# Second mixture of experts: the first layer by Strassen's seven products over 1024 tokens, the second layer with stationary weights

### What does this kernel compute?

```python
N, D, E, F = (3072, 384, 8, 1024)
def _moe2_ref(x, w_gate, w1, w2):
    logits = x @ w_gate
    P = np.exp(logits - logits.max())
    for _ in range(8):
        P /= P.sum(1, keepdims=True) + 1e-09
        P /= P.sum(0, keepdims=True) + 1e-09
        P *= N / E
    out = np.zeros((N, D), dtype=np.float32)
    for e in range(E):
        h = np.maximum(x @ w1[e], 0.0)
        out += P[:, e:e + 1] * (h @ w2[e])
    return out
```

### Which lines change?

The first two chunks of expert 0 stay as they were. Everything behind them is rewritten as 92 groups without a loop. A group is one pair of chunks (1024 tokens), one expert and two hidden tiles (256 of 1024). In the first layer, two of the three tiles of the inner dimension are multiplied by Strassen's scheme of seven products on 2 by 2 blocks (two hidden tiles, two inner tiles, two halves of 512 tokens); the third tile's four products are added to four of the seven in PSUM. That is 11 triples of matmuls with 512 columns where the direct way has 12. The combinations of W1's blocks are made by GpSimd for every group, those of the tokens by GpSimd for every pair. VectorE adds the seven products up to the four hidden tiles, out of two PSUM banks that take turns, then applies the ReLU and the share (broadcast over partitions from DRAM, into which the shares are stored once), and ScalarE and VectorE make high and low parts. In the second layer the W2 tiles are stationary and the hidden tiles move: 12 triples of 512 columns, summed over all experts of a pair in six PSUM banks. TensorE works on the second layer of the group before in between the seven products. At the end of a pair ScalarE copies the sums over `x2T`, TensorE turns them tile by tile (for the first two pairs during the next pair's first groups, for the last one at the end), and the tiles are stored as before. Several buffers of the attention and of the first mixture move so that all fits.

```diff
+            GROUPS = [(p, e, k) for p in range(PAIRS) for e in range(1 if p == 0 else 0, E) for k in range(KT)]
+            NG = len(GROUPS)
+            PRODUCTS = [[(0, 0)], [(2, 1), (4, 2)], [(7, 3)], [(8, 4), (5, 9)], [(3, 5), (5, 6)], [(6, 7)], [(9, 8), (4, 9)]]
+            NM = len(PRODUCTS)
+            X_PARTS = [(0, 3), (3, 5), (5, 7), (7, 8), (8, 10)]
+            X_PART_OF = [1, 1, 2, 5, 3, 4, 5]
+            X_PART_FREE = [2, 4, 5, 6, 7]
+            X_MIXES = [3, 5, 5]
+            HIDDEN = [(0, 0), (1, 0), (1, 1), (0, 1)]
+            BETWEEN = [[2], [4], [6], [8], [10], [11], [12]]
+            BETWEEN_TURNS = [[2], [4, 5, 6], [7], [8], [10], [11], [12]]
+            ring_ps, y_ps = banks[0:2], [banks[2:5], banks[5:8]]
...
+            def pair_before(g):
+                p, first = GROUPS[g][0], first_of(GROUPS[g][0])
+                return p - 1 if p > 0 and 1 <= g - first <= PT // 2 else None
+            def tiles_turned(g):
+                return [2 * (g - first_of(GROUPS[g][0])) - 2 + i for i in range(2)] if pair_before(g) is not None else []
...
+                        source = share_dram[e:e + 1, 2 * NT * p:2 * NT * (p + 1)]
+                        sp.dma_start(share[:, n % 2], bass.AP(source.tensor, source.offset, [[0, P], [1, 2 * NT]])).then_inc(share_loaded[n % 2], 16)
...
+                    def hidden_product(g, j):
+                        p = GROUPS[g][0]
+                        if j == 0:
+                            pe.wait_ge(w1s_lo_done, 2 * (g + 1))
+                            if g == 0:
+                                pe.wait_ge(share_copied, 1)
+                                pe.wait_ge(h_lo4, 2 * FT)
+                                pe.wait_ge(cols_read, SINKHORNS)
+                        pe.wait_ge(xs_lo_done, len(X_PARTS) * p + X_PART_OF[j])
+                        turned = tiles_turned(g)
+                        if j < 2:
+                            need(pe, summed, NM * (g - 1) + 6 + j)
+                        elif j < 4 and turned:
+                            pe.wait_ge(row_kept, PT * pair_before(g) + turned[j - 2] + 1)
+                        elif j == 2:
+                            pe.wait_ge(m1_kept, g + 1)
+                        else:
+                            pe.wait_ge(summed, NM * g + j - 2)
+                        hi, lo = w1s_hi[g % 2], w1s_lo[g % 2]
+                        products(ring_ps[(NM * g + j) % 2][:],
+                                 [((hi[:, a], lo[:, a]), (xs_hi[:, b], xs_lo[:, b])) for a, b in PRODUCTS[j]], True, True)\
+                            .then_inc(product_done, 1)
...
+                    def y_triple(g, n):
+                        p, first = GROUPS[g][0], g == first_of(GROUPS[g][0])
+                        i, d = n // DT, n % DT
+                        a, t = HIDDEN[i]
+                        if d == 0:
+                            if i == 0:
+                                pe.wait_ge(w2s_lo_done, g + 1)
+                            pe.wait_ge(hs_lo_done, 4 * g + i + 1)
+                        if first and g == 0 and n == 0:
+                            pe.wait_ge(row_summed, QT)
+                        elif first and i in (0, 2) and g > 0:
+                            pe.wait_ge(y_kept, 2 * DT * (p - 1) + DT * t + d + 1)
+                        cols = slice(d * P, (d + 1) * P)
+                        slot = g % 2
+                        begins = first and i in (0, 2)
+                        ends = g == last_of(p) and i in (1, 3)
+                        done = products(y_ps[t][d][:], [((w2s_hi[slot][:, a, cols], w2s_lo[slot][:, a, cols]),
+                                                         (hs_hi[slot][:, i], hs_lo[slot][:, i]))], begins, ends)
+                        if d == DT - 1:
+                            done.then_inc(hs_used, 1)
...
+                    def turn_row(g, i):
+                        p, j, bank = pair_before(g), tiles_turned(g)[i], ring_ps[(NM * g + i) % 2]
+                        pe.wait_ge(y_kept, 2 * DT * (p + 1) if j >= QT else 2 * DT * p + DT)
+                        if i == 0:
+                            pe.wait_ge(m1_kept, g + 1)
+                        else:
+                            pe.wait_ge(summed, NM * g + 1)
+                        first = tokens_of(p, 0).start + j * P
+                        for d in range(DT):
+                            last = nc.tensor.transpose(bank[:, d * P:(d + 1) * P], x2T[:, d, first:first + P], ident[:])
+                        last.then_inc(row_turned, 1)
...
+                        between = BETWEEN_TURNS if g < NG and tiles_turned(g) else BETWEEN
+                        n = 0
+                        for j in range(NM):
+                            if g < NG:
+                                hidden_product(g, j)
+                            for stop in between[j]:
+                                if g > 0:
+                                    for n in range(n, stop):
+                                        y_triple(g - 1, n)
+                                n = stop
+                                if len(between[j]) == 3 and stop < between[j][-1]:
+                                    turn_row(g, between[j].index(stop))
...
+                    p = PAIRS - 1
+                    for j in range(PT):
+                        pe.wait_ge(y_kept, 2 * DT * (p + 1) if j >= QT else 2 * DT * p + DT)
+                        if j < 2:
+                            pe.wait_ge(summed, NM * NG)
+                        bank = ring_ps[j] if j < 2 else (y_ps[0] + y_ps[1])[j - 2]
+                        first = tokens_of(p, 0).start + j * P
+                        for d in range(DT):
+                            last = nc.tensor.transpose(bank[:, d * P:(d + 1) * P], x2T[:, d, first:first + P], ident[:])
+                        last.then_inc(row_turned, 1)
...
+                    def keep_m1(g):
+                        act.wait_ge(product_done, NM * g + 1)
+                        need(act, summed, NM * (g - 1) + 2)
+                        nc.scalar.activation(m1[:], ring_ps[NM * g % 2][:], ACT.Copy).then_inc(m1_kept, 1)
+                    def hs_high(g, i):
+                        act.wait_ge(shared, 4 * g + i + 1)
+                        need(act, hs_used, 4 * (g - 1))
+                        nc.scalar.activation(hs_hi[g % 2][:, i], (c11, c21, u3, u2)[i][:], ACT.Copy).then_inc(hs_hi_done, 1)
...
+                    def keep_y(p, t):
+                        act.wait_ge(hs_used, 4 * last_of(p) + 2 * t + 2)
+                        for d in range(DT):
+                            nc.scalar.activation(x2T[:, d, tokens_of(p, t)], y_ps[t][d][:], ACT.Copy).then_inc(y_kept, 1)
...
+                    def plus(g, j, n, out, kept):
+                        dve.wait_ge(product_done, NM * g + j + 1)
+                        tt(out[:], ring_ps[(NM * g + j) % 2][:], kept[:], ALU.add).then_inc(summed, 1)
+                        return NM * g + n
+                    def share_of(g, i, n):
+                        a, t = HIDDEN[i]
+                        row = (c11, c21, u3, u2)[i]
+                        dve.wait_ge(summed, n)
+                        if i == 0:
+                            dve.wait_ge(share_loaded[g // KT % 2], 16 * (g // KT // 2 + 1))
+                        stt(row[:], row[:], 0.0, share[:, g // KT % 2, t * NT:(t + 1) * NT], ALU.max, ALU.mult).then_inc(shared, 1)
+                    def hs_low(g, i):
+                        dve.wait_ge(hs_hi_done, 4 * g + i + 1)
+                        tt(hs_lo[g % 2][:, i], (c11, c21, u3, u2)[i][:], hs_hi[g % 2][:, i].bitcast(F32), ALU.subtract).then_inc(hs_lo_done, 1)
...
+                    def tail(g):
+                        if g < 0:
                             return
-
-                        if not isinstance(e, int):
-
-                            dve.wait_ge(row_summed, QT * (i - G) + 1)
-                            dve.wait_ge(rows_weighted, QT)
-                        for j in range(QT):
-                            dve.wait_ge(rows_ready, QT * i + j + 1)
-                            row = sums[:, g * QT + j, :]
-                            share = weight[:].rearrange("p e t -> p (e t)")[:, bass.ds(e * T + g * QT + j, 1)]
-                            if isinstance(e, int):
-                                nc.vector.tensor_scalar(row, out_ps[j][:, 0:DM], share, None, ALU.mult).then_inc(row_summed, 1)
-                            else:
-                                nc.vector.scalar_tensor_tensor(row, out_ps[j][:, 0:DM], share, row, ALU.mult, ALU.add).then_inc(row_summed, 1)
-
-                    chunks(dve, lambda e: None, body)
+                        dve.wait_ge(summed, NM * g + 6)
+                        n = plus(g, 6, 7, u2, u2)
+                        hs_low(g, 2)
+                        share_of(g, 3, n)
+                    def group(g):
+                        p = GROUPS[g][0]
+                        ends = g == last_of(p) and p < PAIRS - 1
```

(159 more changed lines are left out.)

332 lines of the change are left out of this document (239 added, 93 removed).

### What did one profiled run look like?

The page is one execution under the profiler, slowest core; times in us unless marked ns, Lnnn a source line. Parts: engine busy times, 40 slices in busy tenths (PEclk is TensorE's granted clock), DMA queues, the critical chain, the costliest instruction groups (busy, mean ns, idle before and its releaser), DMA issues.

```text
span 2106.1 us, 31456 instructions
## 1 busy us (share of the span) xinstructions
PE 2051.0 (97%) x12398; PEld 1871.4 (89%) x12398; DVE 840.3 (40%) x1710; ACT 520.7 (25%) x915; POOL 362.3 (17%) x396
## 2 busy tenths in 40 slices
PE   9984999999999999999999999999999999999998
PEld 7983888899989989899998999989999899998997
DVE  7767878742532322323223232232323223232232
ACT  4541232334221311222122122121311222122121
POOL 9732112275000300020011003000300030012101
PEclk9995999999999999999999999999999999999999
DMA  8721223233000100010000001000100010000000
GB/s 282 236 89 73 102 76 110 72 143 120 1 0 0 60 0 0 0 60 0 0 25 35 0 0 39 21 0 0 60 0 0 0 60 0 0 0 15 29 16 30
DMA packets 18943, 92.33 MB, mean 44 GB/s; under 512 B 3136, under 2 KB 6336, under 8 KB 14784
## 3 DMA queue, kind: packets, MB, share of 16 engines
q1 hardware_dynamic: 13504, 56.85, 7.7%
q0 software_dynamic: 5376, 34.61, 4.5%
HBM read 82.01 MB, written 9.44 MB: 43 GB/s over the span
## 4 chain that ended last, share of the span: by engine, by line
PE 87%; DVE 4%; issue 1%; POOL 0%; DMA 0%; ACT 0%; DVEq 0%; POOLq 0%
PE bank L722 84%; PE bank L819 2%; PE bank L769 1%; PE bank L839 1%; DVE reached L1188 0%; DMA x_in<-x_dram,home 0%; DVE w_lo L1116 0%; DVE slot L1085 0%; PE bank L825 0%; PE bank L762 0%; DVE choice L165 0%; DVE w_lo L1121 0%; POOL x_in L1437 0%; DVE best L145 0%; DVE moved L1206 0%
## 5 line engine op out<-in xcount | busy, mean ns | idle before, releaser
L722 PE MATMUL bank<-x_hi,w_hi 128*128 128x512 f32 (+1 forms) x1344 | 521.7, 388 | 3.0 <-DVE h_lo L1070 3.0
L722 PE MATMUL bank<-x_hi,w_lo 128*128 128x512 f32 (+1 forms) x1344 | 515.7, 384 | 0.0
L722 PE MATMUL bank<-x_lo,w_hi 128*128 128x512 f32 (+1 forms) x1344 | 515.6, 384 | 0.0
L722 PE MATMUL bank<-w_hi,h_hi 128*128 128x384 f32 x1536 | 514.0, 335 | 0.0
L722 PE MATMUL bank<-w_hi,h_lo 128*128 128x384 f32 x1536 | 513.7, 334 | 0.0
L722 PE MATMUL bank<-w_lo,h_hi 128*128 128x384 f32 x1536 | 513.4, 334 | 0.0
L1003 ACT ACTIVATE h_hi<-bank 128x512 fp32r<-128x512 f32 x384 | 229.7, 598 | 1128.5 <-PE bank L722 1128.5
L1395 DVE SCALAR_TENSOR_TENSOR h_lo<-bank,h_hi 128x512 fp32r<-128x512 f32 x384 | 265.8, 692 | 547.2 <-ACT h_hi L1003 547.2
L722 PEld LDWEIGHTS bank<-x_hi,w_hi 128*128 128x128 f32 x1344 | 254.2, 189 | 48.3 <-issue 3.3
L722 PEld LDWEIGHTS bank<-x_hi,w_lo 128*128 128x128 f32 x1344 | 254.0, 189 | 45.2
L196 POOL TENSOR_TENSOR w_lo<-w_raw,w_hi 128x384 fp32r<-128x384 f32 x80 | 81.1, 1054 | 1238.3 <-ACT w_hi L184 1238.3
(11 more groups left out here) (190 smaller groups left out, 1540.5 us busy)
## 6 DMA issues: line engine op xcount, KB each, us to landing
w_raw<-moe_w_dram SPq DMA_DIRECT2D x16, 1536.0 KB, 6.5
rows_in<-rkv_rows_dram SPq DMA_DIRECT2D x24, 576.0 KB, 5.4
rkT<-rk_turned_dram SPq DMA_DIRECT2D x24, 512.0 KB, 3.9
x_dram<-x_rows SPq DMA_DIRECT2D x24, 192.0 KB, 5.0
x_in<-x_dram,home POOLq DMA_INDIRECT x24, 3.3
out_dram<-sums,home POOLq DMA_INDIRECT x24, 2.5
w_raw<-moe_w_dram,w_row POOLq DMA_INDIRECT x16, 7.3
u_tok<-u_rows_dram SPq DMA_DIRECT2D x1, 192.0 KB, 4.7
```

The lines of the kernel that those rows point to most:

```text
L722: done = nc.tensor.matmul(out_tile, a, b, start=first and n == 0, stop=last and n == len(terms) - 1, skip_group_check=True)
```

### What were the times without the change?

| | before |
|---|---|
| time, median of 3 (lowest to highest) | 2107.78 us (2107.15 to 2111.18) |
| the profiled execution | 2106.1 us span |
| TensorE matmul busy | 2051.0 us (97%), 12398 matmuls |
| VectorE busy | 840.3 us (40%) |
| ScalarE busy | 520.7 us (25%) |
| GpSimd busy | 362.3 us (17%) |
| chain that ended last, TensorE | 87%, of which `products` (L722) 84% |
| stretch 578 to 2097 us, TensorE busy | 1518.85 of 1519.00 us |
| the same stretch, granted clock of TensorE | 1.00 |
| the same stretch, VectorE, ScalarE, GpSimd busy | 449.02, 321.96, 133.43 us |

### What did the forecast say?

TensorE's matmuls were taken to bound the second mixture. The terms were 2108 - 78 + 8 + 4 + 3 + 2 + 8 = 2055 us; predicted was 2056 us, range 2043 to 2086 us.

### Did it help?

New time over old: 0.9765, so faster.

| | before | after |
|---|---|---|
| median of 4 runs (lowest to highest) | 2107.76 us (2107.15 to 2111.18) | 2057.93 us (2057.53 to 2060.81) |
| the profiled execution | 2106.1 us | 2058.8 us |
| ratio, 95% interval | | 0.9765 [0.9752, 0.9779] |

The kernel is 2.3% faster, 50 us; forecast were 2056 us (the terms of the forecast add up to 2055). The profiled execution of after is the slowest of its four, 2.9 us over their median.

A forecast was written before the change was run, and what follows sets the result against it.

The forecast's parts named there:

- TensorE bounds the part, so its matmuls are to be counted: Second mixture: four groups of 69 matmuls (62.6 us) replace two chunks (66.0 us), 23 times: minus 78 us.
- 72 transposes, 8 us: Turning on TensorE: 72 added transposes at 0.106 us each, plus 8 us.
- Waits, 4 us within the groups, 3 us at the two borders of pairs, 2 us at the start: TensorE's waits: about 0.05 us a group, 4 us; 3 us together at both borders; 2 us at the start.
- The price of a split: Borders of pairs: VectorE splits ten tiles of tokens, 5.9 us; both borders were put at 3 us together.
- The end, 8 us for eight stores at 0.975 us instead of one: Kernel end: eight stores of 0.975 us leave one after another behind the last sums, instead of one: plus 8 us.
- VectorE at 9.6 us of a group's 15.65 us: Each group: 15 VectorE operations, seven from PSUM at about 0.69 us, eight from SBUF at about 0.59 us; this fits.
- The forecast of some 8 us of GpSimd a group: Each group: GpSimd gets some 8 us of work, which fits into the group's 15.65 us.
- The rival: 1.5 us of waiting in each group, 2189 us: Engine chain with two banks for seven products: 92 waits give 138 us back; slower by over 0.2% had chance 0.08.

### Why was the prediction right?

The main cause of the outcome is the count of TensorE's matmuls in the first layer: Strassen's scheme takes 3 of 72 matmuls of 512 columns from every one of 92 groups, at 0.2267 us from start to start, 62.6 us. With that scheme alone undone and all else kept, the kernel took 2108.39 us, no different from the kernel before (ratio 0.9995 [0.9984, 1.0005]), where the change has 0.9765. With a twelfth triple put back into every group, and VectorE's instructions untouched, it took 2121.5 us, 63.6 us more than the changed kernel (2057.93 us).

Point by point:

- *TensorE bounds the part, so its matmuls are to be counted (78 us less for 23 replacements of two chunks by four groups).* Right. The rewritten part took 1519.4 us before, and TensorE's steps give 92 x 69 x 0.2267 = 1439.1 us after, 80.3 us less. About 63 us are Strassen's. Of the other nearly 18 us, 15.6 come from the second layer, where 36 matmuls of 512 columns stand for 48 of 384, with the same columns and a quarter fewer starts (4416 starts 173.6 ns apart before, 3312 starts 226.8 ns apart after). The last 2 us are steps of 512 columns, which were 227.2 ns on average before (some up to 236 ns) and 226.8 ns after; why is open.
- *72 transposes, 8 us.* A turning of three costs TensorE 0.34 us, the slower start behind it included (0.25 us until the next matmul starts, then 0.32 instead of 0.23 us to the one after it): 5.4 us for the 16 within the groups. The other 8 lie in the end of the span.
- *Waits, 4 us within the groups, 3 us at the two borders of pairs, 2 us at the start.* The sum of 9 was under the 14.1 us left of the 1458.6 us (1458.6 - 1439.1 - 5.4), and the shares were the wrong way round. Within a pair there was no wait at all, over 400 us at a time, though VectorE was 70% busy. The start cost 2.5 us by the distances between TensorE's starts, near the forecast. At the borders it was 11.1 us by the same distances, not 3: with the splits of tokens into high and low part cut to one column there, the rewritten part was 11.1 us shorter and the kernel took 2048.14 us. The price of a split was taken as VectorE's own 5.9 us, spread over free time; what counts is that it stands in order ahead of the sum that frees one of two banks, and that it waits for ScalarE first.
- *The end, 8 us for eight stores at 0.975 us instead of one.* Measured 9.2 us (9.2 to 18.4 us). Eight stores for one are seven steps more, which at 0.975 us are 6.8 us and not 8; but the step between stores is 1.28 us, not the 0.975 us of the operation, so they are 9.0 us. Counting eight steps for seven hid part of that. With only the last tile stored the same end took 11.8 us, as the turning and copying of the last tiles comes to light then.
- *VectorE at 9.6 us of a group's 15.65 us.* Measured 10.9 us (279.8 us busy in 400 us within a pair). One 512-column operation with both inputs in SBUF was put at 0.59 us, a third of a 1536-column one, and took 0.69 us alone. Beside GpSimd's elementwise work it took more: the ReLU-with-share on two of the four hidden tiles mostly 1.44 us where it overlapped, 1.07 us on average. It did not matter, as VectorE had time left. The forecast of some 8 us of GpSimd a group was right (198.9 us busy in 400 us, 7.8 us a group).
- *The rival: 1.5 us of waiting in each group, 2189 us.* It did not happen. For most products three or four triples of the group before's second layer, 2.0 to 2.7 us, lie between a product and the next use of its bank, besides the product in the other bank.

The terms after the fact: 80.3 us less for matmuls; against that 5.4 us of turning, 14.1 us of waits and restarts, 9.2 us at the end, and 4.3 us in the part in front, which lay up to 4.0 us apart among the traces with the change: 47.3 us, the difference of the two spans. The forecast had 53 us. Its misses went both ways, 2.3 us too little for the matmuls and 2.6 us too much for the turning against 5.1, 1.2 and 4.3 us too little for waits, end and front, and the profiled execution was 2.9 us slower than the median. That the median came within 2 us of the forecast is partly luck; the mechanism, and the size of its main term, are not.

The rest of the change (stationary W2, shares on its input, experts summed in PSUM) brings nothing by itself: without Strassen's scheme it made the rewritten part 10.1 us shorter and the end 9.2 us longer. Whether Strassen's scheme would fit into the kernel without it was not tried.

### What carries over to other kernels?

Where one engine is busy without a gap, count its instructions at their start-to-start time in the trace. Moving work from it to engines that have time left paid in full here within the pairs (VectorE went from 30% to 70% busy there), with independent work on TensorE between each hand-over and the next use of its bank; two PSUM banks were enough for seven products. Price the borders of stages separately: a split of new operands that stands in order in front of a bank's release costs idle time on the bounding engine. And a result that is complete only at the very end turns into a queue of stores there: it took 9.2 us, nearly all of the 10.1 us that the rest of the change saved without Strassen's scheme.

### What did the runs show of the hardware?

- GpSimd's elementwise work slowed VectorE's operations with two SBUF inputs, and not those with one input in PSUM. With GpSimd's work cut to one column, the ReLU-with-share on two of the hidden tiles went from 1072 to 699 ns on average and their low part from 860 to 691 ns, while the sum of a PSUM bank and an SBUF tile stayed (686 and 687 ns). The averages mix two kinds: the ReLU-with-share took 0.69 us where GpSimd was idle and mostly 1.44 us where its elementwise work overlapped (107 of the 182 from 590 us on), and the one on the other two tiles, at a time when GpSimd is idle, 685 ns. The Trainium skill, "GPSIMD Engine Reference", section Specifications, says that GpSimd's SBUF interfaces are shared with VectorE, with contention for VectorE instructions that have two SBUF inputs or run in a 2-port mode; for those with two SBUF inputs the trace agrees. In this kernel 103.5 us of VectorE's busy time came of it, and 4.3 us of TensorE's waits.
- Matmuls of these `float32r` operands, each with new stationary weights, started 226.7 ns apart with 512 columns and 173.6 ns apart with 384, at a granted clock of 1.00. The Trainium skill, "TensorE: Matmul & The Clock Gate", section Back-to-back issue gap, gives about 131 ns at 512 columns for matmuls in a real kernel's stream, and N/2.4 + 2.5 ns for a single one, from which an estimate at 512 is 215.8 ns. The trace agrees with neither: the measured step is 96 ns longer than the one and 11 ns longer than the other, and the measurement decides.
- Indirect stores of GpSimd left 1.28 us apart: 0.97 us busy and 0.30 us that the profile shows as issue.
- Short waits can cost clock as well as time. With a twelfth triple in every group, three waits of TensorE within 11 us at each border between pairs (the last of 1.9 us) were followed by about 3 us at a granted clock of 0.50, with matmuls 427 ns apart. Behind the same three waits in the changed kernel the granted clock stayed 1.00. Which waits bring it down is not shown.
- Behind a wait, the second matmul started 306 ns after the first instead of 227 ns; behind three transposes, the second matmul started 312 to 319 ns after the first.
